# Softmax sums from a column of ones beside the values, bias tables on GpSimd, later early loads, and another order where attention hands over to the experts

### What is the reference?

```python
# attention: batch 4, heads 8, seq 768, head_dim 64, n_global 8, n_local 96
keep = is_global | is_local
scores = scale * q @ k.T - slope[h] * dist
scores = np.where(keep, scores, -1e9)
a = np.exp(scores - scores.max(-1))
a = a / (a.sum(-1) + 1e-09)
x = (a @ v)                                  # 3072 tokens x 512
# mixture: 8 experts, d_ff 1024
do_compute = x @ w_skip > 0
logits = x[do_compute] @ w_gate;  e = argmax(logits);  gate = softmax(logits)[e]
x[do_compute] += gate * (relu(x @ w1[e]) @ w2[e])
# gated layer: d_ff 1536
out = (sigmoid(x @ w_gate2) * (x @ w_val)) @ w_out
```

### What does the change do?

A column of ones is put beside each head's 64 values, so that the product of probabilities and values also gives the sum of the exponentials; ScalarE no longer accumulates it, and `o_evac` reads it from PSUM, adds 1e-9 and inverts it after the product. The bias tables of head pairs 1 to 3 are written by GpSimd. Loads of raw tiles 4 to 7, of the second value tile and of the router wait for the first scores, and the first expert's weights are loaded in rounds of batches 0 and 1. TensorE's row transposes go ahead of the values in a round, the choice is made in one round and the ranks come one round earlier. At the end of attention the last batch's rows are placed ahead of the table's rows, the latter are added by a product with the identity, `rows_past` comes earlier on GpSimd, and SyncE loads the second expert's pieces 4 to 7 ahead of six of the pad stores and pieces 0 to 3 after the first slot's rows are in. Two warm-up runs on TensorE are shortened.

```diff
-    CHOOSE, RANK = NQ + 1, NQ + 3
+    CHOOSE, RANK = NQ + 1, NQ + 2
...
+        def biases(eng, pr):
+            for h in (2 * pr, 2 * pr + 1):
+                slope = -HD ** 0.5 * 2.0 ** (-8.0 * (h + 1) / NH)
+                eng.tensor_scalar(bias_0[:, h, :], dist[:, WIN:], slope, None, ALU.mult)
+                eng.tensor_scalar(bias_win[:, h, own_columns(h % 2)], dist[:, 0:P], slope, None, ALU.mult)
+                outer = slice(0, HD2) if h % 2 else slice(P, WIN)
+                ins = eng.tensor_scalar(bias_win[:, h, outer], dist[:, P:WIN], slope, None, ALU.mult)
+            ins.then_inc(bias_done, 1)
... SyncE
-            for m in range(2, RAWS):
+            for m in range(2, 4):
                 load_qk(m)
-            sp.dma_start(router[:].rearrange("p c e -> p (c e)"), w_route).then_inc(router_loaded, 16)
-            load_v(1)
...
+            sp.wait_ge(s_done, 4)
+            for m in range(4, RAWS):
+                load_qk(m)
+            load_v(1)
+            sp.dma_start(router[:].rearrange("p c e -> p (c e)"), w_route).then_inc(router_loaded, 16)
             sp.wait_ge(pad_ready, 1)
             sp.dma_start(table[0:SLOT, :].rearrange("(t p) c -> p t c", p=P), pad[:]).then_inc(zeroed, 16)
-            for j in range(4):
-                load_w(0, j, j)
...
-                    if b == 1 and n % 3 == 2:
-                        load_w(0, 4 + g // 3, 4 + g // 3)
+                    if b < 2 and g % 3 == 2:
+                        load_w(0, 4 * b + g // 3, 4 * b + g // 3)
...
+            sp.wait_ge(first_in, 16)
             for j in range(4):
                 load_w(1, j, 8 + j)
             sp.wait_ge(pad_ready, 1)
             sp.wait_ge(ends_done, 1)
-            sp.wait_ge(first_in, 16)
...
             for e in range(2):
                 pad_region(e)
+            for j in range(4, 8):
+                load_w(1, j, 8 + j)
             sp.wait_ge(srow_in, 16)
             for e in range(2, NE):
                 pad_region(e)
... GpSimd
+                if b == 0:
+                    pool.wait_ge(bias_done, 1)
+                    for pr in range(1, NPAIR):
+                        biases(pool, pr)
...
+            rows_past(NB)
             all_scattered(NB - 1)
             for t in range(NQ // 2):
                 pool.wait_ge(mixed_stored[t], 16 * (NB - 1))
             pool.dma_start(srow[:], table[0:SLOT, :].rearrange("(t p) c -> p t c", p=P)).then_inc(first_in, 16)
-            rows_past(NB)
             scatter(NB, range(NQ))
... VectorE
-                dve.wait_ge(norm_chain, 2 * n + 2)
+                turned = o_bank[:, 0:4 * VD].rearrange("p (j t d) -> p j t d", j=2, t=2)
+                total = rsum[:, n % 2]
                 dve.wait_ge(pv_done, 2 * n + 2)
+                dve.tensor_scalar(total, turned[:, :, :, HD], 1e-9, None, ALU.add).then_inc(norm_chain, 1)
+                dve.wait_ge(norm_chain, 2 * n + 1)
+                dve.reciprocal(total, total).then_inc(norm_chain, 1)
                 if beside:
                     beside()
+                dve.wait_ge(norm_chain, 2 * n + 2)
...
                     if b and g == CHOOSE:
-                        choose(b, 0)
-                    if b and g == CHOOSE + 1:
-                        choose(b, 1)
-                        choose(b, 2)
+                        for part in range(3):
+                            choose(b, part)
...
-                    if b == 0 and g % 3 == 0 and g // 3 + 1 < NPAIR:
-                        biases(g // 3 + 1)
... ScalarE
                     ins = act.activation(prob[s % RING][:, t, columns(s, t)], score[s % RING][:, t, columns(s, t)], ACT.Exp,
-                                         bias=lowest[:, s % RING, t:t + 1], scale=-1.0,
-                                         accum_out=sums[:, s // 2 % RING, s % 2, t:t + 1])
+                                         bias=lowest[:, s % RING, t:t + 1], scale=-1.0)
... TensorE
-            keep_busy(20)
+            keep_busy(8)
...
                         prob_transposes(n - 1)
+                    if b and g < NQ:
+                        row_transposes(b, g, x_number(b, g))
                     if n >= 2:
                         values(n - 2, beside)
-                    if b and g < NQ:
-                        row_transposes(b, g, x_number(b, g))
...
-            keep_busy(8)
+            keep_busy(6)
             ranks(NB, parts_last)
-
-            pe.wait_ge(first_in, 16)
-            for c in range(KC):
-                for t in range(2):
-                    at = (2 * c + t) * P
-                    pe.matmul(pair67[:, at:at + P], srow[:, t, c * P:(c + 1) * P], ident[:], is_transpose=True,
-                              start=(at % 512 == 0), stop=(at % 512 == 512 - P), skip_group_check=True)
-            keep_busy(8)
+            keep_busy(6)
             for half in range(2):
                 for t in range(NQ):
...
-                            ins = pe.matmul(pair67[:, c * SLOT:(c + 1) * SLOT], x[:, t, c * P:(c + 1) * P], at_spot[:, t],
-                                            start=False, stop=(t == NQ - 1 and x is lastl), skip_group_check=True)
+                            pe.matmul(pair67[:, c * SLOT:(c + 1) * SLOT], x[:, t, c * P:(c + 1) * P], at_spot[:, t],
+                                      start=(t == 0 and c == 2 * half and x is lasth), stop=False, skip_group_check=True)
+            pe.wait_ge(first_in, 16)
+            for half in range(2):
+                for c in (2 * half, 2 * half + 1):
+                    for t in range(2):
+                        at = (2 * c + t) * P
+                        ins = pe.matmul(pair67[:, at:at + P], srow[:, t, c * P:(c + 1) * P], ident[:],
+                                        start=False, stop=(c % 2 == 1 and t == 1), skip_group_check=True)
                 ins.then_inc((half_t_done, st_done)[half], 1)
```

More of the change, by code:

```diff
@@ L45, in build @@
     RING = 4
+    VD = HD + 1
+    VALUES = 3 * 2 * NQ * VD
     KC = DM // P
@@ L122, in build @@
         lowest = small("lowest", [P, RING, 2], f32)
-        sums = small("sums", [P, RING, 2, 2], f32)
         rsum = small("rsum", [P, 2, 2, 2], f32)
-        guard = small("guard", [P, 2, 2], f32)
         logit = small("logit", [P, NQ, NE + 1], f32)
@@ L140, in build @@
         row_i = small("row_i", [P, NQ], i32)
+        row_i_last = small("row_i_last", [P, NQ], i32)
         counts = small("counts", [P, NE], f32)
@@ L180, in build @@
         vs = [None, None]
-        vs[1] = att("vs1", [P, 3 * 2 * NQ * HD], f32)
+        vs[1] = att("vs1", [P, VALUES + 4], f32)
         raw = [att(f"raw{i}", [P, PAIRQ + PAIRK], f32) for i in range(RAWS)]
-        vs[0] = att("vs0", [P, 3 * 2 * NQ * HD], f32)
+        vs[0] = att("vs0", [P, VALUES + 4], f32)
         score = [att(f"score{i}", [P, 2, WIN], f32) for i in range(RING)]
@@ L209, in build @@
         lastl = beside("lastl", [P, NQ, DM], f32r)
-        beside = place(SMALL + 2 * UNIT + 4 * 3 * 2 * NQ * HD)
+        beside = place(SMALL + 2 * UNIT + 4 * (VALUES + 4))
         lasth = beside("lasth", [P, NQ, DM], f32r)
         at_spot = beside("at_spot", [P, NQ, SLOT], f32r,
-                         end=SMALL + 2 * UNIT + 4 * 3 * 2 * NQ * HD + 4 * RAWS * (PAIRQ + PAIRK))
+                         end=SMALL + 2 * UNIT + 4 * (VALUES + 4) + 4 * RAWS * (PAIRQ + PAIRK))
         moe = place(SHARED + 4 * 4 * FF)
@@ L262, in routing_parts @@
         def routing_parts(bank):
-            return [bank[:, 2 * P:2 * P + NQ * LPAD].rearrange("p (t e) -> p t e", e=LPAD),
+            return [bank[:, 4 * VD + 4:4 * VD + 4 + NQ * LPAD].rearrange("p (t e) -> p t e", e=LPAD),
                     bank[:, 3 * P:3 * P + (NQ + 1) * NE].rearrange("p (t e) -> p t e", e=NE)]
@@ L443, in value_a @@
         def value_a(n, t, half, qi):
-            at = ((2 * t + half) * NQ + qi) * HD
-            return vs[n // 3 % 2][:, at:at + HD]
+            at = ((2 * t + half) * NQ + qi) * VD
+            return vs[n // 3 % 2][:, at:at + VD]
         def value_b_of(n, qi):
-            at = 4 * NQ * HD + qi * P
-            return vs[n // 3 % 2][:, at:at + P]
+            at = (4 * NQ + 2 * qi) * VD
+            return vs[n // 3 % 2][:, at:at + 2 * VD]
         def x_parts(sb, q, k):
@@ L492, in load_v @@
                     sp.wait_ge(pv_done, 2 * 3 * (i - 1))
-                sp.dma_start(vs[i % 2][:], values_of[i]).then_inc(v_loaded[i % 2], 16)
+                sp.dma_start(vs[i % 2][:, 0:VALUES], values_of[i]).then_inc(v_loaded[i % 2], 16)
             def load_w(e, j, n):
@@ L576, in _ @@
                 pad_region(e)
[L577 to L583, removed]
             with sp.Fori(0, (NE - 2) // 2) as e2:
                 for u in range(2):
-                    expert(2 * e2 + u)
-            expert(NE - 2)
+                    e = 2 * e2 + u
+                    for j in range(8):
+                        load_w(e + 2, j, 8 * (e + 2) + j)
             def load_gated(n):
@@ L670, in _ @@
```

(29 more changed lines are left out.)

### Where does the old version spend its time?

The page is one execution under the profiler, slowest core; times in us unless marked ns, Lnnn a source line. Parts: engine busy times, 40 slices in busy tenths (PEclk is TensorE's granted clock), DMA queues, the critical chain, the costliest instruction groups (busy, mean ns, idle before and its releaser), DMA issues.

```text
span 987.3 us, 19338 instructions
## 1 busy us (share of the span) xinstructions
PE 947.1 (96%) x6954; PEld 808.8 (82%) x6955; DVE 638.1 (65%) x1465; ACT 496.0 (50%) x1094; POOL 195.1 (20%) x213
## 2 busy tenths in 40 slices
PE   7799899778999999989999999999999999999998
PEld 6688788768898989867888888888888888888887
DVE  4867676535566356558777768576787747676553
ACT  4788687234454144244444556345455635444443
POOL 3403431501111111302223100223220012322100
PEclk8899999898999999999999999999999999999999
DMA  9588894876777356244112234521212441120343
GB/s 343 174 317 300 308 328 184 307 251 226 247 263 246 127 193 233 87 149 128 64 43 65 64 101 126 201 62 46 64 43 90 134 137 52 58 65 1 86 140 95
DMA packets 60054, 151.80 MB, mean 154 GB/s; under 512 B 5952, under 2 KB 12096, under 8 KB 57920
## 3 DMA queue, kind: packets, MB, share of 16 engines
q1 hardware_dynamic: 53872, 129.58, 39.2%
q0 software_dynamic: 6096, 21.10, 6.1%
HBM read 122.26 MB, written 28.40 MB: 153 GB/s over the span
## 4 chain that ended last, share of the span: by engine, by line
PE 74%; DMA 2%; DVE 1%; issue 1%; SPq 1%; ACT 0%; POOLq 0%; POOL 0%; DVEq 0%
PE bank L1994 33%; PE bank L1718 13%; PE bank L1720 13%; PE bank L1719 13%; PE bank L1984 1%; PE bank L1929 1%; DMA wraw<-in_w_dram 1%; DMA srow<-row_table 0%; PE bank L2047 0%; SPq L569 0%; DMA xq<-mixed 0%; DVE xl L1363 0%; DMA mixed<-rrow,dest 0%; SPq L571 0%; PE bank L2053 0%
## 5 line engine op out<-in xcount | busy, mean ns | idle before, releaser
L1994 PE MATMUL bank<-xh,ws_h 128*128 128x512 f32 x490 | 190.8, 389 | 1.6 <-ACT p L1641 1.6
L1994 PE MATMUL bank<-xh,ws_l 128*128 128x512 f32 x490 | 190.6, 389 | 0.0
L1994 PE MATMUL bank<-xl,ws_h 128*128 128x512 f32 x490 | 190.6, 389 | 0.0
L820 POOL TENSOR_TENSOR p<-p,p 128x512 f32<-128x512 f32 x35 | 46.4, 1325 | 390.9 <-DVE p L1340 390.9
L1718 PE MATMUL bank<-woh,hh 128*128 128x512 f32 x288 | 112.9, 392 | 0.0
L1720 PE MATMUL bank<-woh,hl 128*128 128x512 f32 x288 | 112.2, 390 | 0.0
L1719 PE MATMUL bank<-wol,hh 128*128 128x512 f32 x288 | 112.1, 389 | 0.0
L1994 PEld LDWEIGHTS bank<-xh,ws_h 128*128 128x128 f32 x490 | 92.0, 188 | 21.6 <-ACT p L1641 2.1
L1994 PEld LDWEIGHTS bank<-xh,ws_l 128*128 128x128 f32 x490 | 92.0, 188 | 19.2
L1994 PEld LDWEIGHTS bank<-xl,ws_h 128*128 128x128 f32 x490 | 92.0, 188 | 18.8
L1445 ACT ACTIVATE prob<-score,lowest 128x192 f32<-128x192 f32 (+1 forms) x192 | 82.8, 438 | 18.3 <-DVE lowest L957 18.3
(11 more groups left out here) (277 smaller groups left out, 2057.8 us busy)
## 6 DMA issues: line engine op xcount, KB each, us to landing
wraw<-in_w_dram SPq DMA_DIRECT2D x64, 512.0 KB, 5.1
vs<-in_values_of_dram SPq DMA_DIRECT2D x16, 1152.0 KB, 6.4
graw<-in_w_gated_dram SPq DMA_DIRECT2D x36, 512.0 KB, 3.5
woraw<-in_w_out_dram SPq DMA_DIRECT2D x72, 256.0 KB, 2.7
raw<-in_qk_dram SPq DMA_DIRECT2D x48, 320.0 KB, 6.9
mixed<-xs SPq DMA_DIRECT2D x12, 512.0 KB, 6.5
xq<-mixed SPq DMA_DIRECT2D x12, 512.0 KB, 6.3
out_dram<-ostage SPq DMA_DIRECT2D x22, 256.0 KB, 2.0
```

The source lines that it names most:

```text
L820: pool.tensor_tensor(p7[:], p7[:], p1[:], ALU.add).then_inc(u3_done, 1)
L1994: ins = pe.matmul(bank, w[:, a + k], x[:, q, k], start=(first and k == 0 and i == 0), stop=(k == 1 and i == 2), skip_group_check=not first)
```

### What were the times without the change?

| Engine | busy us | share of the span | instructions |
|---|---|---|---|
| PE (TensorE matmul) | 947.1 | 96% | 6954 |
| PEld (weight load, beside PE) | 808.8 | 82% | 6955 |
| DVE (VectorE) | 638.1 | 65% | 1465 |
| ACT (ScalarE) | 496.0 | 50% | 1094 |
| POOL (GpSimd) | 195.1 | 20% | 213 |

### What happened to the run time?

Run time stayed within half a per cent, up by 0.42%.

The changed kernel takes 994.27 us, the median of five runs (989.55 to 996.81), against 989.47 us before (987.97 to 990.35). The ratio is 1.0042 with a 95% interval of 1.0025 to 1.0059: it is slower, by about half a per cent. The profiled execution of the changed kernel took 996.81 us, the longest of its five, so its trace shows more loss than the median does.

A forecast was written before the change was run, and what follows sets the result against it. The prediction took TensorE to bound the kernel almost everywhere; 12 us gained at the start plus 16 at the end, minus 25 inside attention, left 3 us gained, about 987 us, range 976 to 997.

The forecast's parts named there:

- The start: First scores and bias tables: tables written by idle GpSimd and fewer early loads gain an estimated 12 us.
- a start that gives only 6 us: Strongest counter-case: first loads still arrive late, only the table's 6 us is gained, near 994 us; slower was given 0.29.
- The row transposes ahead of the values: Inside attention: transposes wait for VectorE's copy after the minima, some 1.5 us a round, 15 rounds, 21 us lost.
- The ranks one round earlier: Inside attention: `chosen` comes late by about 1.2 us in three batches, 4 us lost.
- The lighter exponentials on ScalarE: Almost everywhere: they pay little because TensorE bounds the kernel; no size given.
- The end of attention: Placing first hides waits, about 8 us; earlier w2 loads, about 9 us; counted as 16 us gained together.
- as forecast (9): First expert: issuing w2 loads first removes TensorE's 7.37 us wait for hTl and a slowed product, about 9 us.
- the next slot's rows then become the tight transfer: End of attention: the reason given for counting 16 us for the gains of about 8 and 9 us.

### Why was the prediction wrong?

The main cause of the measured outcome is the new order within a round: TensorE transposes a finished row ahead of the values, and that transpose needs a PSUM bank that VectorE copies out only after the minima of the scores just made. In the changed kernel TensorE waits 18.6 us for this copy in 15 rounds, against 4.1 us before. With the values put back ahead of the row transposes and all else left as changed, the kernel takes 975.79 us, 0.9889 of the kernel before, where the full change takes 994.27 us, 1.0042 of it. With this order alone put into the kernel before, it takes 1009.46 us against 988.2, 21.3 us more. The rest of the change is a gain that this order more than eats up. The prediction had this loss in its sum. What it had too large is the gain at the end of attention, 16 us against 7.2 measured, and the start's gain, of which some 4 us, beside the price of the earlier ranks, were lost again before attention ended; so a forecast of 987 us, 3 us faster, met 994.27.

Point by point, as the prediction put it:

- **The start, 12 us gained by bias tables on GpSimd and fewer early loads: right where it arises, not kept.** With the values put back ahead, so that the order is the old one, the first row transposes start at 45.01 us instead of 56.09, 11.1 us earlier. The tables on GpSimd remove the whole stop of 5.77 us. The stop within the first scores stays: 3.68 us in the changed kernel, ending at 12.76 us, where 3.50 us ended at 14.64 before. The prediction named 994 us for a start that gives only 6 us; the kernel came out there, but by another way. By the last ranks only 4.3 us of the 11.1 are left (178.24 us against 182.56), and the earlier ranks account for only 2.7 us of that loss. The start was not run by itself.
- **The row transposes ahead of the values, 21 us lost: right in mechanism, somewhat high in size.** The order costs 15.1 us by the ratios or 18.5 us by the medians when it is undone in the changed kernel, and 21.3 us when it is added to the old one. That the last figure meets the forecast is partly luck: in that trace the waits for the copy grew by 17.2 us, from 4.1 to 21.3, and the rest came with stretches of lower granted clock, which the forecast did not have. The step was read from one round: minima, then copy, then transposes, with nothing between to fill the time. One round grew from 3.73 to 5.09 us. TensorE did not run the values in that time, although with the old order they run in just this place. The Trainium skill, "PSUM — Partial Sum Buffer", section "Engine vs sequencer instructions", says that matmuls start and complete in program order, and the trace agrees: in one round of the changed kernel the transposes start at 111.08 us and the values only behind them, at 112.13.
- **The ranks one round earlier, 4 us lost: nearly right.** TensorE waits 2.7 us ahead of the ranks of three batches, 0.9 each.
- **The lighter exponentials on ScalarE pay little: nothing speaks against it, and no run has them alone.** ScalarE's busy time fell from 496.0 to 480.0 us. The sums now taken after the product, for which the prediction had no term, make the values wait 0.2 us in all for VectorE's lengthened chain.
- **The end of attention, 16 us gained by placing the last rows first and by earlier weight loads: this is the step that failed.** With only this part of the change the kernel gains 7.2 us (0.9927; 7.9 by the medians). In its own trace the stretch concerned is 11.4 us shorter, in the trace of the full change 6.4; neither is 16. In the traces of the old and the changed kernel the term comes apart. From the last ranks to the first expert's first product it took 18.66 us and takes 13.50: 5.2 us gained, not 8, because with the wait for the rows hidden VectorE's table of slots ends last (below). The first slot's second layer took 21.56 us with its wait for the weights and takes 12.10: 9.5 us gained, as forecast (9). But two waits arose that the sum did not have. Ahead of the first product TensorE now stands idle for 3.19 us, the granted clock falls to 0.50, the 1.2 GHz level, and the first layer takes 14.70 us instead of 11.76, 2.9 us lost. Then the rows of slot 2 come 3.50 us late, and the second slot takes 28.63 us instead of 23.38, 5.3 us lost. The prediction took 1 us off for the latter ("the next slot's rows then become the tight transfer"); here it cost as much as the gain ahead of the first product. With the end of attention alone changed, the second slot takes 24.01 us, so the size of this loss depends on what else is changed.

The clock behind the late first product, in the windows view of the changed kernel (length of the stretch, busy us of TensorE, granted clock, DMA share, GB/s):

```profile
205.00:210.00 5.00, 2.84 (x25) 0.98 0.97 317
210.00:215.00 5.00, 3.97 (x18) 0.50 1.04 396
```

The third slot's rows (slot 2, counted from 0) are late because GpSimd may fetch them only after the last six pad stores have landed. The changed kernel issues these behind the four weight loads, from 225.39 us on, into a full DMA (a share of 1.00 from 230 to 260 us); the eight pad stores take 7.4 to 11.9 us to land, 3.0 to 6.4 before. The chain that ended last in the changed kernel runs through exactly this:

```profile
233.38 7.93 DMA row_table<-pad
...
245.28 7.47 DMA srow<-row_table
252.75 0.04 issue
252.79 1.09 PE bank L1916 x8
```

With the second expert's first four weight loads issued early again, the kernel takes 989.54 us (1.0010 of the kernel before), some 3 us less than the full change, and this wait falls to 2.01 us: the loads that were held back are part of it. They are not behind the late first product, which waits 3.41 us there too, and 3.03 us when only the end of attention is changed. The waits view calls that wait "issue", but the instructions that write and read the table of slots, `tab`, show what stands in it. VectorE writes the table until 207.92 us, and only then can TensorE's queue load from it the two numbers that the expert's loop needs. In the view of this tile, the kernel before first, then the changed one (count, durations in ns, first and last start in us):

```profile
L1151 DVE CAST tab<-tab_f x1: 172/172/172, 193.8 to 193.8; 128x24 int32<-128x24 f32 x1
L1934 PEldq TENSOR_LOAD <-tab x1: 402/402/402, 198.5 to 198.5; - x1
...
L1140 DVE CAST tab<-tab_f x1: 170/170/170, 207.8 to 207.8; 128x24 int32<-128x24 f32 x1
L1920 PEldq TENSOR_LOAD <-tab x1: 495/495/495, 208.2 to 208.2; - x1
L1921 PEldq TENSOR_LOAD <-tab x1: 995/995/995, 209.1 to 209.1; - x1
```

Before, the table was ready at 193.98 us and both loads were over while TensorE still placed rows, until 199.72 us. In the changed kernel placing ends at 207.84 us, so the table and the loads stand bare: the second load ends at 210.1 us, the product starts at 211.03. From the end of the table to the first product it is 3.1 us here, 3.5 with the second expert's weights issued early, 2.9 with the values put back ahead of the row transposes and 3.0 with only the end of attention changed. No run makes the table earlier, so this cause is read from traces alone, and the last 0.9 us stay open.

With the measured terms, -11.1 for the start, -7.2 to -7.9 for the end, +15.1 to +18.5 for the order and +2.7 for the ranks, the sum lies between 1.2 us faster and 2.9 us slower [-11.1 - 7.9 + 15.1 + 2.7 and -11.1 - 7.2 + 18.5 + 2.7]; measured are 4.2 us by the ratio and 4.8 us by the medians. The 1 to 6 us that are missing stand within attention, where the prediction had no term for them. With the values put back ahead, the stretch from the first row transposes to the last ranks takes 133.23 us against 126.47 before, 6.8 us more: 2.7 for the ranks, 3.5 less for the copy, and, where the kernel before has neither, 3.8 us of idle time that the profile calls "issue" and two stretches at a granted clock of 0.50 (90.7 to 94.2 and 176.0 to 179.4 us), worth some 3.4 us (an estimate: half of their length); that is 6.4 of the 6.8. The changed kernel has 3.4 us of such idle time there and 0.50 from 49.4 to 56.2 and from 100.6 to 104.0 us. What causes these idle times no run here settles.

### What carries over to other kernels?

When a step is moved ahead on an in-order engine, ask what it waits for at the new place in the same round, not whether its data were ready at the old one: the step moved here needs a copy that another engine makes late in the round, and the work that used to cover the copy now stands behind the wait. When a long wait is taken away, write down which transfer or table arrives next and by how much it beats the engine; here the table of slots held back 3 us of a gain of 8, and a lower clock and the late rows took back half of a forecast of 16 us. A change of several parts can lose by one of them: without the moved row transposes the same change gains 1.1%.

### What did the runs show of the hardware?

A VectorE operation on 128x128 elements that takes 0.21 to 0.22 us alone took 2.36 us in the kernel before while GpSimd subtracted, in the timelines of VectorE and GpSimd:

```profile
28.93 0.21 DVE L868 TENSOR_SCALAR bias<-dist 128x128 f32<-128x128 f32 x1
29.07 2.36 DVE L869 TENSOR_SCALAR bias_win<-dist 128x128 f32<-128x128 f32 x1
...
28.91 2.44 POOL L699 TENSOR_TENSOR w1l<-wraw,w1h 128x1024 fp32r<-128x1024 f32 x1
```

It ends at 31.43 us, within 0.1 us of GpSimd's end at 31.35, and the VectorE operations of 1.06 and 1.02 us ahead of it and behind it end as close to a GpSimd operation (28.91 and 28.83, 32.37 and 32.32 us). So it looks as if it stood still rather than ran more slowly. The Trainium skill, "SBUF — State Buffer", section "SBUF: two separate sides", calls the port pair that the two engines share an exclusive lock, which a GpSimd operation, or a VectorE operation of certain kinds, holds for a whole instruction; the trace agrees, with the ends 0.1 us apart. The same table operation on GpSimd took 0.57 us (8.46 us in the changed kernel), slower than VectorE alone and a quarter of what VectorE took while GpSimd worked.

TensorE's lower clock cost nearly as much as the idle time beside it. In the changed kernel the granted clock fell to 0.50 at 209.8 us, within the 3.19 us of idle time, and products of 128x256 started 0.21 us apart until 216.5 us, against 0.12 us after that: the first layer took 2.9 us longer. With the second expert's weights issued early, TensorE waited 3.41 us at this place, and the clock was at 0.50 only from 207.0 to 210.4 us. Within attention the clock fell to 0.50 at 49.4 us, 0.6 us after TensorE had stood idle for 1.68 us, and stayed there for 6.8 us.
